# The last expert stretch takes the width of its first product from a branch

## The diff under test

The last stretch loses its own case. It reads the width number of its stretch on TensorE and goes through the same three-way branch as the other stretches, so its code after the loop now holds three bodies of the second part (320, 352 and 384 columns), of which one is executed, where it held one of 384 columns.

```diff
                 pe.wait_ge(weights_cut, 2 * CUTS * before + CUTS)
                 first_product(g, before, 0)
-                if last:
-                    first_product(g, before, 1)
-                else:
-                    step = pe.value_load(widths_i[0:1, bass.ds(g, 1)], min_val=0, max_val=len(WIDTHS) - 1)
-                    for k, width in enumerate(WIDTHS):
-                        with pe.If(step == k):
-                            first_product(g, before, 1, width)
+                step = pe.value_load(widths_i[0:1, bass.ds(g, 1)], min_val=0, max_val=len(WIDTHS) - 1)
+                for k, width in enumerate(WIDTHS):
+                    with pe.If(step == k):
+                        first_product(g, before, 1, width)
                 pe.wait_ge(weights_cut, 2 * CUTS * before + 2 * CUTS)
```

## The computation

```python
def _moe2_ref(x, w_gate, w_noise, noise, w1, w2):      # x 2304 x 512, E = 8 experts, F = 1024
    logits = x @ w_gate
    noise_scale = np.log1p(np.exp(x @ w_noise))
    noisy_logits = logits + noise_scale * noise
    top2 = np.argpartition(-noisy_logits, 2, axis=1)[:, :2]
...
    for e in range(E):
        for k in range(2):
            mask = top2[:, k] == e
...
            h = np.maximum(x[mask] @ w1[e], 0.0)
            out[mask] += top2_w[mask, k, None] * (h @ w2[e])
```

## Baseline

| | |
|---|---|
| time, median of 3 runs | 1057.14 us (1054.77 to 1057.57) |
| profiled execution, its own time | 1054.02 us |
| span of its profile | 1051.8 us |
| PE busy | 1019.2 us (97%) |
| PE weight load busy | 937.0 us (89%) |
| POOL, DVE, ACT busy | 540.3, 444.6, 365.5 us |
| mean granted clock of TensorE | 0.992 |
| L1588, each of six forms of the first product | 77.2 to 78.0 us |
| L1612, ps_turn, each of three forms of the second product | 74.9 to 76.2 us |

### Profiler output for the unedited kernel

One profiled execution on the slowest core, in us unless ns is written; L12 is line 12 of the kernel. 1 busy time (PEld: TensorE's weight loads), 2 busy tenths in 40 slices (PEclk: granted clock), 3 DMA queues, 4 the chain that ended last, 5 costly groups with the idle time before them and its releaser, 6 DMA issues.

```text
span 1051.8 us, 16706 instructions
## 1 busy us (share of the span) xinstructions
PE 1019.2 (97%) x5927; PEld 937.0 (89%) x5928; DVE 444.6 (42%) x935; ACT 365.5 (35%) x679; POOL 540.3 (51%) x426
## 2 busy tenths in 40 slices
PE   7999999888999999999999999999999999999996
PEld 5999999777989898989899988989898989898995
DVE  5889888654224233333425742222232223222211
ACT  5989988744212222222223411212121212111110
POOL 8688998620000202020202229968778887878742
PEclk9999999999999999999999999999999999999998
DMA  8788886282980101010401165362717163634303
GB/s 176 166 197 201 202 210 155 60 257 79 372 317 2 60 0 60 0 60 0 140 1 68 64 251 119 92 173 65 195 35 215 20 194 65 190 70 140 41 5 46
DMA packets 73682, 125.25 MB, mean 119 GB/s; under 512 B 13074, under 2 KB 30610, under 8 KB 73635
## 3 DMA queue, kind: packets, MB, share of 16 engines
q1 hardware_dynamic: 64594, 103.74, 33.5%
q0 software_dynamic: 8960, 20.61, 9.9%
q10 hardware_dynamic: 80, 0.29, 0.1%
HBM read 78.73 MB, written 36.67 MB: 110 GB/s over the span
## 4 chain that ended last, share of the span: by engine, by line
PE 72%; POOL 1%; issue 1%; DVE 1%; ACT 0%; POOLq 0%; DVEq 0%
PE ps_turn L1612 11%; PE ps_b L1588 10%; PE ps_x L1588 10%; PE ps_x L1683 9%; PE ps_a L1665 9%; PE ps_b L1665 9%; PE ps_small L1612 8%; PE ps_a L1568 1%; PE ps_small L1560 1%; PE ps_turn L1550 1%; POOL w_high L1143 1%; POOL w_low L1149 1%; POOL out L1191 0%; PE ps_small L1542 0%; POOLq L887 0%
## 5 line engine op out<-in xcount | busy, mean ns | idle before, releaser
L1134 POOL DMA_INDIRECT expert_rows<-x_rows,slot_idx x36 | 41.7, 1159 | 306.0 <-DVE slot_idx L1488 296.9
L1191 POOL DMA_INDIRECT out<-y_tile,out_rows x40 | 63.3, 1582 | 76.7 <-DVE y_tile L1352 72.4
L1221 ACT CAST xT_high<-ps_a 128x512 fp32r<-128x512 f32 x40 | 23.3, 588 | 196.9 <-PE ps_a L1568 196.9
L1588 PE MATMUL ps_b<-xT_high,w_high 128*128 128x256 f32 (+3 forms) x256 | 78.0, 305 | 2.1 <-DVE xT_low L1336 1.4
L1289 ACT COPY prod<-ps_a 128x384 f32<-128x384 f32 x48 | 23.1, 481 | 162.1 <-PE ps_b L1665 162.1
L1495 DVE TENSOR_TENSOR prod<-ps_b,prod 128x384 f32<-128x384 f32 x48 | 26.8, 557 | 123.9 <-ACT prod L1289 123.9
L1588 PE MATMUL ps_x<-xT_high,w_high 128*128 128x256 f32 (+3 forms) x256 | 77.3, 302 | 0.0
L1588 PE MATMUL ps_x<-xT_low,w_high 128*128 128x256 f32 (+3 forms) x256 | 77.2, 302 | 0.0
L1588 PE MATMUL ps_x<-xT_high,w_low 128*128 128x256 f32 (+3 forms) x256 | 77.2, 302 | 0.0
L1588 PE MATMUL ps_b<-xT_low,w_high 128*128 128x256 f32 (+3 forms) x256 | 77.2, 301 | 0.0
L1588 PE MATMUL ps_b<-xT_high,w_low 128*128 128x256 f32 (+3 forms) x256 | 77.2, 301 | 0.0
(11 more groups left out here) (267 smaller groups left out, 3026.5 us busy)
## 6 DMA issues: line engine op xcount, KB each, us to landing
spare<-e_w SPq DMA_DIRECT2D x16, 1024.0 KB, 5.3
w_raw<-e_w SPq DMA_DIRECT2D x16, 1024.0 KB, 8.4
expert_rows<-zeros SPq DMA_DIRECT2D x8, 1290.0 KB, 15.2
ex_rows<-expert_rows SPq DMA_DIRECT2D x40, 258.0 KB, 3.9
k_raw<-kT SPq DMA_DIRECT2D x31, 288.0 KB, 4.7
out<-zeros SPq DMA_DIRECT2D x11, 512.0 KB, 10.6
q_raw<-qT SPq DMA_DIRECT2D x16, 288.0 KB, 4.8
q_mix<-q_top SPq DMA_DIRECT2D x16, 288.0 KB, 3.6
```

Of the source, the lines that this page charges most:

```text
L1134: nc.gpsimd.indirect_dma_start(out=rows_dram, out_offset=bass.IndirectOffsetOnAxis(ap=slot_idx[:, k, t:t + 1], axis=0), in_=x_rows[:, t, : ...
L1191: nc.gpsimd.indirect_dma_start(out=out, out_offset=bass.IndirectOffsetOnAxis(ap=out_rows[:, j:j + 1], axis=0), in_=y_tile[j][:], in_offset ...
L1221: nc.scalar.copy(xT_high[:, :, j * P:(j + 1) * P], ps_xT[j % XS][:].rearrange("p (c t) -> p c t", t=P)).then_inc(xhigh, 1)
L1588: mm = nc.tensor.matmul(ps_hT[q % HS][:, 0:rows.stop - rows.start], lhsT[:, c, f * P:(f + 1) * P], rhs[:, c, rows], start=(n == 0), stop=( ...
```

## Timing with the edit

The kernel needs nearly the same time, 0.32% less.

| | before | after |
|---|---|---|
| median | 1056.48 us (12 runs, 1054.1 to 1061.18) | 1052.89 us (12 runs, 1050.2 to 1054.97) |
| ratio to before | | 0.9968, 95% interval 0.9955 to 0.9982 |
| profiled execution, its own time | 1054.02 us | 1051.86 us |
| span of its profile | 1051.8 us | 1049.7 us |
| PE busy | 1019.2 us | 1018.4 us |

The change makes the kernel faster by 3.6 us by the medians, 0.3%; the interval runs from 1.9 to 4.8 us. The three runs of before known at the prediction are among the twelve.

The account below looks back on a forecast made before the run. The prediction took TensorE to bound the kernel in the last stretch. From 1057.14 us it took off 2.57 for the columns and added 0.99 for a gap at the branch: 1055.6 us, range 1053.8 to 1058.0.

Parts of the forecast that it names:

- what bounds the end: Last stretch: TensorE's matmuls run without a gap to 1042 us; weights are cut 9 us before the second product starts.
- the size of the saving: Second part of the last stretch's first product, 16.65 us at 384 columns: 2.57 us less at 320, 1.29 at 352, or nothing.
- its likeliest case: Last stretch takes 320 columns, saving 2.57 us: chance 45%, against 33% for 352 and 22% for 384.
- the price of the branch: Code after the loop, met for the first time: an idle gap of about 1.0 us (0.99), as in the loop's first round.
- the range: Whole kernel: 1053.8 to 1058.0 us around the predicted 1055.6 us.
- a gain of over 0.3%: Whole kernel faster by over 0.3% (3.2 us): chance 0.05, against 0.92 for within 0.3% and 0.03 for slower.

## Afterwards

### Why the prediction was partly right, and where it failed

**The cause of the gain.** The last stretch of the expert stage computed the second part of its first product over 384 columns, and its expert needed only 320. With the branch its 96 matmuls follow each other at 146.7 ns instead of 173.4 (14.08 and 16.65 us): 2.57 us saved, on an engine that has no idle time from there to the end. With the columns cut alone, by straight code, the kernel took 1052.74 us and its stage 452.26 us, against 1052.89 and 452.38 for the change. With the branch alone, at 384 columns, the stage took 454.80 us against 454.62 before. In the traces the columns are the whole gain.

**Right: what bounds the end.** The prediction held that whatever TensorE saves in this part reaches the end, since GpSimd has cut the last weights long before the second product starts. In the kernel after, that cut ends at 1006.4 us and the second product starts at 1012.65, 6.3 us later, and takes 27.24 us, against 27.25 before.

**Right: the size of the saving, and its likeliest case.** It gave the last expert at most 576 rows with a chance of 45% and 2.57 us for it; both came out.

**Wrong: the price of the branch.** The prediction added 0.99 us for a gap behind the branch, as the first round of the loop shows it. The gap was read rightly: with the branch taken out of the loop it vanished. But it was carried over to the last stretch, where its size is 0.

What decides is where the compiled code lies. TensorE's instructions come in transfers of 16 KB, 256 instructions. One branch of this kind is three tests with bodies of some 200 instructions between them, so that behind the first body two jumps follow. The third test is where the first of them lands. Counted in blocks of 256 from the start of TensorE's program, the third test and the code behind the branch lie at 23.7 and 24.5 in the loop, in two blocks, and at 28.1 and 28.9 in the last stretch, in one. In the loop's first round the missing block is transferred while the second part ends, and TensorE is 1.0 to 1.4 us late. In the last stretch the block of the third test also holds the start of the second product. With 80 instructions added to a body that is never executed, the code behind the last branch moved from 28.9 to 29.2, into the next block, and a gap of 0.94 us stood ahead of the second product. Both that kernel and the changed one start a transfer at 1011 us; with the 80 instructions it brings a block that is needed at once, in the changed kernel one that is needed only later.

Which block a transfer brings is my reading of the counts; that the gaps end a fixed time after a transfer is measured. Every gap at a branch, eight in six traces, ended 1.68 to 1.84 us after a transfer of 16 KB had landed, while in the changed kernel the second product started 0.54 us after one, without a gap. The counts fit too: the compiled programs of the kernel before, the changed one, the one with the 80 instructions and the one without the loop's branch are 28.3, 29.9, 30.3 and 26.7 blocks long, and their traces hold 28, 29, 30 and 26 transfers of 16 KB, one for each boundary between blocks. With the bodies in reverse order the jumps came ahead of the second part: 2.67 us of idle time, a stage of 456.72 us, and a median of 1056.44 us, ratio 0.9991 (0.9972 to 1.001).

The Trainium skill ("Runtime: NRT & Kernel Launch", section "Instruction fetch mechanics") says that instructions are fetched in blocks of 16 KiB, one after the other, and that a taken branch to a block that isn't loaded must wait for its transfer. The traces agree: 28 transfers of 16 KB before, and a gap only where the last of the jumps enters a new block. A jump into a new block isn't enough: in the last stretch of the changed kernel the first jump goes from 27.3 to 28.1 and costs nothing. By my reading the block had come with the transfer that started at 1004.0, while the second part ran.

**Wrong: the range.** The prediction took 1055.6 us with a low end of 1053.8; the change measured 1052.89. With the false 0.99 us left out its own sum, 1057.14 - 2.57, is 1054.6, and from the later median of before, 1056.48, it is 1053.9. About 1.0 us remains between 2.57 and the measured 3.6. The interval of 1.9 to 4.8 us holds 2.57, so nothing has to be explained; the kernel with the columns cut by straight code is 3.3 us under before, nearly the same excess with no branch. How much runs differ ahead of the change is plain in the traces: the expert stage began at 587.44 to 590.26 us in kernels whose code up to there does the same, while the stage's own length follows the sum of its parts within 0.2 us (454.62, 452.38, 452.26, 454.80). Whether a small part of the excess is real stays open. The range was too narrow for the spread that three runs 2.8 us apart already showed. For the same reasons it gave a gain of over 0.3% a chance of only 0.05; the measured ratio is a gain of 0.32%, with an interval from 0.18% to 0.45%, so on which side of 0.3% the gain lies isn't decided.

### What to carry to other kernels

When an engine is busy to the end, columns left out of its last stretch are time saved one for one, and the same piece at the smaller width elsewhere in the trace gives the size. In these kernels a three-way branch cost nothing once its code had been run through before, or where its last jump stayed in the block of the test ahead of it. Met for the first time it left TensorE idle for 0 to 2.7 us, by the place of the code and the order of the bodies, and in its profiled execution the longest gap was followed by 1.8 us more, lost to a lower clock. So try the likeliest body first, look at the blocks of 256 instructions behind the branch, and don't carry the gap of one place over to another without knowing where the code lies. For a change worth 0.2% read the stage in two traces; medians of a dozen runs leave it in an interval of 3 us.

### What the runs showed of the hardware

- Eighty instructions that are never run, added ahead of code that is, gave TensorE a gap of 0.94 us. Each of the eight gaps at a branch ended 1.68 to 1.84 us after an instruction transfer of 16 KB had landed, and the transfers themselves took 0.9 to 1.4 us: in the loop's first round the gap was 0.96 us with a transfer of 0.88 us, and 1.37 us with one of 1.31 us.
- After the first round the loop of the expert stage needed no instruction transfer of 16 KB at all from 700 to 985 us, though its body has 1,127 instructions of TensorE by the compiled program (four and a half blocks). What was transferred once stayed for the five rounds that followed.
- A gap of 2.67 us was followed, half a microsecond after work began again, by at least 3.2 us at a granted clock of 0.51, in which a matmul of 320 columns came every 0.27 us instead of 0.147. Behind the gaps of about 1 us the granted clock stayed at 1.00.
